# A token mixer, a routed expert layer and a gated MLP on one core: two instructions change places in the gate halves of the last stage

## The chip, the core and the metric

The kernel runs on one core of a Trainium2 chip. A core has a matrix engine (TensorE, PE in the profile; its loads of the stationary operand are PEld), a vector engine (VectorE, DVE), a scalar engine (ScalarE, ACT), a general engine (GpSimd, POOL) and an engine that only issues transfers (SyncE, SP). Each runs its own list of instructions in order; between engines only semaphores order the work. The metric is the time of one execution on the device, in microseconds (us).

## The reference

Three layers follow one another; the change lies in the third, a gated MLP over 1536 tokens with 512 features and 1536 hidden units.

```python
def _moe2_ref(x, w_gate, w_val, w_out) -> np.ndarray:
    g = x @ w_gate
    silu = g * (1.0 / (1.0 + np.exp(-g)))
    val = x @ w_val
    return (silu * val @ w_out).astype(np.float32)

def reference(**kwargs):
    ...
    attn_out = _attn_ref(**attn_kwargs)
    B, H, S, D = attn_out.shape
    x = np.ascontiguousarray(attn_out.transpose(0, 2, 1, 3)).reshape(B * S, H * D)
    x = _moe_ref(x=x, **moe_kwargs)
    return _moe2_ref(x=x, **moe2_kwargs)
```

`_attn_ref` is attention in a window of 16 tokens and over block summaries, `_moe_ref` sends each token to one of eight experts.

## The kernel before

Every product of float32 matrices is made of three matmuls of split operands: each operand is a high part, rounded to a 32-bit format that the matrix engine reads faster, and a low part, the rest; high by high, high by low and low by high are summed. "Cast" below is the copy on ACT that makes a high part, "low part" the subtraction on DVE that makes the rest. A low part can only be made once its cast is there.

The MLP works on three blocks of 512 tokens. Block 0 goes first, chunk by chunk of 128 hidden units. Blocks 1 and 2 go together, two chunks (a **pair**, `g` = 0 to 5) at a time, in a scheme of seven products instead of eight. A pair has two **halves**: `h` = 2g makes the gate values of the pair, `h` = 2g+1 its `w_val` values. A half is seven products (`product(h, n)`), each of six matmuls of 128x128 by 128x512 (lines L1022 to L1024, twice). They are issued in the order 0, 5, 1, 4, 6, 2, 3 of their numbers in the scheme, and share four PSUM banks: product 0 fills bank 0, product 5 bank 1, product 1 adds to bank 0, products 4 and 6 fill banks 2 and 3, products 2 and 3 add to banks 2 and 3. In the order of issue they are called first to seventh product here.

Before product 1 may add to bank 0, ACT must have copied product 0 out of it (L1356, into `first_sum`, semaphore `first_copied`). DVE then adds the second product to that copy (L1895, `first_summed`); after the fourth product it makes `third_sum` (L1906, `third_summed`) out of bank 2, and the sixth product, which adds to that bank, waits for it. Then come `c22` (L1917), `c12` (L1925) and `c21` (L1929). In a gate half ACT takes the sigmoids of the four results and POOL or DVE multiply them in; in a value half the four activations are multiplied by the four results. What belongs to token block 1, two pieces of h per pair, is split at once and goes into the output product: `pair_high` (L1350) and `pair_low` (L1884) split the piece `act11` in the middle of the value half; the last piece, `act21`, is ready only after the seventh product (L1932, `h21_ready`). PE multiplies the pair's two pieces with `w_out` after the seven products of the **next** gate half (`out_pair`). What belongs to token block 2 is kept (`late`) for the end.

In between, ACT and DVE split the weights of the next half: `wop_hi_plain` (L1302, L1303), `wop_hi_sums` (L1307) and `wop_lo` (L1854), and POOL makes their sums (`w_sums`, L627 to L632). The sigmoid of `act11` in a gate half writes over the buffer that the first piece of the pair before was split from, and waits until both pieces of that pair are split (`pair_split`).

In the profile `first_sum`, `third_sum` and `c22` are parts of the tile `raw`, `c12`, `c21`, `act11` and `act22` parts of `part_sums`, `act12` and `act21` parts of `sg`. Nothing plans the order: each engine's list is the order of the code.

Of the kernel before, what the change touches and what calls it, by code (L numbers as in the profile page):

```python
# [64 lines left out]
PAIRS = FC // 2  # L65
# [61 lines left out]
def build(nc, q, k, v, modality_id, w_gate, modality_bias, w1, w2, w_up, w_val, w_out,  # L127
          t_ident, t_att, t_small, out):
    ctx = ExitStack()
    with ctx:  # L130
# [9 lines left out]
        def sem(name):  # L140
            return ctx.enter_context(nc.semaphore(name))
# [121 lines left out]
        act11, act22, act12, act21 = part_sums[:, 2, :], part_sums[:, 3, :], sg[:, 0, :], sg[:, 1, :]  # L263
# [70 lines left out]
        pair_sig, pair_silu, late_ready, h21_ready = sem("pair_sig"), sem("pair_silu"), sem("late_ready"), sem("h21_ready")  # L334
# [6 lines left out]
        def wait(eng, s, n):  # L341

            if not isinstance(n, int) or n > 0:
                eng.wait_ge(s, n)
# [713 lines left out]
        def _(act):  # L1058
# [238 lines left out]
            def wop_hi_plain(h):  # L1297
                act.wait_ge(rw_in[h % 2], 16 * (h // 2 + 1))
                if h == 0:
                    act.wait_ge(xop_split, NOP)  # L1300
                first = rw[:, h % 2, :, 0:P].rearrange("p (o k) f -> p o k f", k=2)
                nc.scalar.copy(wops[h % 2][:, 0:2, 0, :].rearrange("p o (k f) -> p o k f", k=2), first).then_inc(wop_hi_ready, 1)  # L1302
                nc.scalar.copy(wops[h % 2][:, 2, 0, :].rearrange("p (k f) -> p k f", k=2), rw[:, h % 2, 2:4, P:2 * P]).then_inc(wop_hi_ready, 1)  # L1303

            def wop_hi_sums(h):
                act.wait_ge(w_summed, 4 * (h + 1))
                nc.scalar.copy(wops[h % 2][:, 3:NOP, 0, :], w_sums[:]).then_inc(wop_hi_ready, 1)  # L1307
# [31 lines left out]
            def pair_act(g, n, dst, src, landed, count):  # L1339
                act.wait_ge(landed, count)  # L1340
                if g > 0:
                    if n in (0, 3):
                        act.wait_ge(pair_split, 2 * g)
                    else:
                        act.wait_ge(late_ready, 2 * g)
                nc.scalar.activation(dst, src, ACT.Sigmoid).then_inc(pair_sig, 1)

            def pair_high(g, i, src, landed, count):
                act.wait_ge(landed, count)
                nc.scalar.copy(h2T[:, i, 0, :], src).then_inc(pair_hi, 1)  # L1350

            for h in range(HALVES):
                g, ready = h // 2, h > 0 and h + 1 < HALVES
                act.wait_ge(prod_done, NOP * h + 1)
                wait(act, c21_ready, h)
                nc.scalar.copy(first_sum, ps[:, 0, :]).then_inc(first_copied, 1)  # L1356
                if ready:
                    wop_hi_plain(h + 1)
                if h % 2 == 0:
                    pair_act(g, 0, act11, ps[:, 0, :], prod_done, NOP * h + 3)  # L1360
                else:
                    pair_high(g, 0, act11, c11_taken, h + 1)
                if ready:
                    wop_hi_sums(h + 1)
                if h % 2 == 0:
                    pair_act(g, 1, act22, c22, c22_ready, h + 1)
                    pair_act(g, 2, act12, c12, c12_ready, h + 1)
                    pair_act(g, 3, act21, c21, c21_ready, h + 1)
                elif g < PAIRS - 1:
                    pair_high(g, 1, act21, h21_ready, g + 1)  # L1370


            def late_high(chunks):
# [17 lines left out]
        def _(dve):  # L1391
# [451 lines left out]
            def wop_lo(h, n):  # L1843
                dve.wait_ge(wop_hi_ready, 3 * h + n + 1)
                slot = wops[h % 2]
                if n == 0:
                    hi, lo = (slot[:, 0:2, a, :].rearrange("p o (k f) -> p o k f", k=2) for a in range(2))
                    src = rw[:, h % 2, :, 0:P].rearrange("p (o k) f -> p o k f", k=2)
                elif n == 1:
                    hi, lo = (slot[:, 2, a, :].rearrange("p (k f) -> p k f", k=2) for a in range(2))  # L1850
                    src = rw[:, h % 2, 2:4, P:2 * P]
                else:
                    hi, lo, src = slot[:, 3:NOP, 0, :], slot[:, 3:NOP, 1, :], w_sums[:]
                V.tensor_tensor(lo, src, hi, ALU.subtract).then_inc(wop_split, 1)  # L1854
# [27 lines left out]
            def pair_low(g, i, src):  # L1882
                dve.wait_ge(pair_hi, 2 * g + i + 1)
                V.tensor_tensor(h2T[:, i, 1, :], src, h2T[:, i, 0, :], ALU.subtract).then_inc(pair_split, 1)  # L1884
# [6 lines left out]
            for h in range(HALVES):  # L1891
                g, ready = h // 2, h > 0 and h + 1 < HALVES
                dve.wait_ge(prod_done, NOP * h + 2)
                dve.wait_ge(first_copied, h + 1)
                V.tensor_tensor(first_sum, ps[:, 1, :], first_sum, ALU.add).then_inc(first_summed, 1)  # L1895
                if ready:
                    wop_lo(h + 1, 0)
                if h % 2 == 0:
                    dve.wait_ge(pair_sig, 4 * g + 1)
                else:  # L1900
                    dve.wait_ge(prod_done, NOP * h + 3)
                    dve.wait_ge(c11_taken, h)
                V.tensor_tensor(act11, act11, ps[:, 0, :], ALU.mult).then_inc(c11_taken, 1)
                dve.wait_ge(prod_done, NOP * h + 4)
                dve.wait_ge(first_summed, h + 1)
                V.tensor_tensor(third_sum, ps[:, 2, :], first_sum, ALU.add).then_inc(third_summed, 1)  # L1906
                if ready:
                    wop_lo(h + 1, 1)
                if h % 2 == 1:
                    pair_low(g, 0, act11)  # L1910
                dve.wait_ge(prod_done, NOP * h + 5)
                dve.wait_ge(third_summed, h + 1)
                if h % 2 == 1:
                    dve.wait_ge(pair_silu, 3 * g + 1)
                else:
                    wait(dve, late_ready, 2 * g - 1)
                V.tensor_tensor(c22, ps[:, 3, :], third_sum, ALU.add).then_inc(c22_ready, 1)  # L1917
                if ready:
                    wop_lo(h + 1, 2)
                dve.wait_ge(prod_done, NOP * h + 6)  # L1920
                if h % 2 == 1:
                    dve.wait_ge(pair_silu, 3 * g + 2)
                else:
                    wait(dve, late_ready, 2 * g)
                V.tensor_tensor(c12, ps[:, 2, :], first_sum, ALU.add).then_inc(c12_ready, 1)  # L1925
                dve.wait_ge(prod_done, NOP * (h + 1))
                if h % 2 == 1:
                    dve.wait_ge(pair_silu, 3 * (g + 1))
                V.tensor_tensor(c21, ps[:, 3, :], first_sum, ALU.add).then_inc(c21_ready, 1)  # L1929
                if h % 2 == 1:  # L1930
                    dve.wait_ge(c21_ready, h + 1)
                    V.tensor_tensor(act21, act21, c21, ALU.mult).then_inc(h21_ready, 1)  # L1932
                    if g < PAIRS - 1:
                        pair_low(g, 1, act21)

            late_low(range(1))
            pair_low(PAIRS - 1, 1, act21)
# [29 lines left out]
```

## Time and profile before

| | before |
|---|---|
| median of 3 runs | 599.68 us (598.64 to 600.15) |
| the profiled execution's own time | 596.56 us |
| its span, first to last instruction | 594.7 us |
| granted TensorE clock over the span | 0.997 |
| PE busy | 571.9 us, 96% |
| DVE busy | 329.0 us, 55% |
| ACT busy | 261.0 us, 44% |
| POOL busy | 185.7 us, 31% |

The seven-product stage lies at 403 to 549 us of the span. A PE row of the trace begins when a matmul is issued and carries a modelled end; matmuls overlap, so the distance from start to start is the pace.

### The profile page before, as it was taken

Reading aid. Unit: us, or ns where it says so; the run is one execution under the profiler, and the core shown is the slowest. Engines: PE = TensorE matmul, PEld = TensorE weight load, DVE = VectorE, ACT = ScalarE, POOL = GpSimd, SP = SyncE. Lnnn points to the kernel's source line nnn. Section 1 sums busy time; section 2 is a strip of 40 time slices with the busy share of each in tenths; the row PEclk is TensorE's granted clock in tenths of the full one; section 3 lists DMA queues with packets and bytes.
Section 4 is the critical chain, followed back from the end, with each engine's and each line's share of the span. In section 5 each row is a group of like instructions: output and inputs, shape, how many; then the busy total and the mean of one; then the engine's idle time right before and its main releaser. Section 6 shows DMA issues by size and latency. Waiting matters only on the chain.

```text
span 594.7 us, 9805 instructions
## 1 busy us (share of the span) xinstructions
PE 571.9 (96%) x2921; PEld 472.0 (79%) x2922; DVE 329.0 (55%) x823; ACT 261.0 (44%) x565; POOL 185.7 (31%) x196
## 2 busy tenths in 40 slices
PE   5899999899999999999999999999999999999996
PEld 3788888788888888888787888888787877878784
DVE  5766677769436551222356478854847547483700
ACT  4787877972245542112335554343333233231500
POOL 4552225104250002000004133215647575453311
PEclk9999999999999999999999999999999999999998
DMA  8975668523368642111166413413112111100100
GB/s 188 182 204 135 152 153 254 181 87 124 122 117 251 227 150 90 53 36 53 39 193 197 142 53 107 123 36 107 35 36 72 33 40 35 36 1 0 72 35 35
DMA packets 80875, 62.23 MB, mean 105 GB/s; under 512 B 46768, under 2 KB 65600, under 8 KB 80832
## 3 DMA queue, kind: packets, MB, share of 16 engines
q1 hardware_dynamic: 71664, 44.62, 27.9%
q10 hardware_dynamic: 6176, 8.67, 4.6%
q0 software_dynamic: 2992, 8.42, 3.8%
q8 instruction: 21, 0.34, 0.3%
q14 instruction: 22, 0.18, 0.1%
HBM read 49.62 MB, written 12.07 MB: 104 GB/s over the span
## 4 chain that ended last, share of the span: by engine, by line
PE 82%; ACT 5%; DVE 5%; DMA 3%; issue 3%; SPq 1%; ACTq 0%; POOLq 0%; POOL 0%; DVEq 0%
PE ps L1022 6%; PE ps L1024 6%; PE ps L1023 6%; PE ps L961 5%; PE ps L962 5%; PE ps L963 5%; PE ps L816 4%; PE ps L858 4%; PE ps L818 4%; PE ps L860 4%; PE ps L817 4%; PE ps L859 4%; PE ps L738 3%; PE ps L951 3%; PE ps L953 3%; PE ps L952 3%
## 5 line engine op out<-in xcount | busy, mean ns | idle before, releaser
L1022 PE MATMUL ps<-xops,wops 128*128 128x512 f32 x168 | 66.0, 393 | 3.8 <-ACT raw L1356 3.8
L1023 PE MATMUL ps<-xops,wops 128*128 128x512 f32 x168 | 65.4, 389 | 0.0
L1024 PE MATMUL ps<-xops,wops 128*128 128x512 f32 x168 | 65.4, 389 | 0.0
L597 POOL TENSOR_TENSOR x2in<-x2in,sorted__53 128x512 f32<-128x512 f32 x12 | 13.4, 1119 | 135.4 <-DMA x2in<-y_sorted 134.7
L1097 ACT ACTIVATE pr<-sm,smin 128x184 f32<-128x184 f32 x96 | 42.3, 444 | 7.4 <-DVE smin L1459 6.8
L858 PE MATMUL ps<-wx,hT 128*128 (+1 forms) x112 | 44.9, 401 | 0.7 <-DVE hT L1580 0.7
L816 PE MATMUL ps<-wx,xT 128*128 (+1 forms) x112 | 45.4, 405 | 0.0
L818 PE MATMUL ps<-wx,xT 128*128 (+1 forms) x112 | 43.9, 392 | 0.0
L860 PE MATMUL ps<-wx,hT 128*128 (+1 forms) x112 | 43.9, 392 | 0.0
L817 PE MATMUL ps<-wx,xT 128*128 (+1 forms) x112 | 43.8, 391 | 0.0
L859 PE MATMUL ps<-wx,hT 128*128 (+1 forms) x112 | 43.8, 391 | 0.0
L1157 ACT CAST hT<-ps 128x512 fp32r<-128x512 f32 x28 | 15.2, 590 | 64.5 <-PE ps L835 64.4
L738 PE MATMUL ps<-kT,qT 128*128 128x368 f32 x96 | 41.2, 512 | 0.8 <-DVE qT L1627 0.6
L1022 PEld LDWEIGHTS ps<-xops,wops 128*128 128x128 f32 x168 | 31.5, 188 | 12.4 <-ACT raw L1356 5.9
L1024 PEld LDWEIGHTS ps<-xops,wops 128*128 128x128 f32 x168 | 31.5, 188 | 6.6
L1023 PEld LDWEIGHTS ps<-xops,wops 128*128 128x128 f32 x168 | 31.5, 188 | 6.4
L1088 ACT COPY pT<-ps 128x512 f32<-128x512 f32 (+2 forms) x51 | 28.5, 559 | 18.1 <-PE ps L758 15.3
L961 PE MATMUL ps<-wo,h2T 128*128 128x512 f32 x88 | 34.7, 395 | 0.2 <-DVE h2T L1884 0.2
L951 PE MATMUL ps<-x2T,wr 128*128 128x512 f32 x88 | 34.6, 394 | 0.0
L953 PE MATMUL ps<-x2T,wr 128*128 128x512 f32 x88 | 34.3, 390 | 0.0
L963 PE MATMUL ps<-wo,h2T 128*128 128x512 f32 x88 | 34.3, 390 | 0.0
L962 PE MATMUL ps<-wo,h2T 128*128 128x512 f32 x88 | 34.3, 390 | 0.0
(277 smaller groups left out, 1413.4 us busy)
## 6 DMA issues: line engine op xcount, KB each, us to landing
raw<-in_moe_w_dram SPq DMA_DIRECT2D x24, 512.0 KB, 5.4
xin<-x_in_slots ACTq DMA_DIRECT2D x16, 256.0 KB, 2.7
y_sorted<-ysb ACTq DMA_DIRECT2D x14, 256.0 KB, 2.0
vm<-in_v_dram SPq DMA_DIRECT2D x16, 192.0 KB, 3.8
raw<-in_moe_w_gate_dram SPq DMA_DIRECT2D x12, 256.0 KB, 3.1
raw<-in_moe_w_val_dram SPq DMA_DIRECT2D x12, 256.0 KB, 3.3
raw<-in_moe_w_out_dram SPq DMA_DIRECT2D x12, 256.0 KB, 3.8
x2in<-y_sorted SPq DMA_DIRECT2D x12, 256.0 KB, 3.5
```

The costliest lines, as they stand in the source:

```text
L816: mm(o_, xh, hi, start=(c == 0), stop=False)
L817: mm(o_, xh, lo, start=False, stop=False)
L818: last = mm(o_, xl, hi, start=False, stop=(c == KD - 1))
L858: mm(y, hh, hi, start=(c == 0), stop=False)
L859: mm(y, hh, lo, start=False, stop=False)
L860: last = mm(y, hl, hi, start=False, stop=(c == KF - 1))
L961: mm(o, hh, hi, start=first, stop=False)
L962: mm(o, hh, lo, start=False, stop=False)
L963: last = mm(o, hl, hi, start=False, stop=end)
L1022: mm(o, wh, xh, start=(fresh and kk == 0), stop=False, skip_group_check=True)
L1023: mm(o, wh, xl, start=False, stop=False, skip_group_check=True)
L1024: last = mm(o, wl, xh, start=False, stop=(ends and kk == 1), skip_group_check=True)
```

## The change

In a gate half from the second pair on, ACT now copies the first product out before it casts the last piece of h of the pair before, and DVE adds the second product before it makes that piece's low part. Up to now both stood at the end of the value half, ahead of them. The sixth pair's last piece is split behind the loop, as before.

```diff
@@ scalar engine
                 act.wait_ge(prod_done, NOP * h + 1)
                 wait(act, c21_ready, h)
                 nc.scalar.copy(first_sum, ps[:, 0, :]).then_inc(first_copied, 1)
+                if h % 2 == 0 and g > 0:
+                    pair_high(g - 1, 1, act21, h21_ready, g)
                 if ready:
                     wop_hi_plain(h + 1)
                 if h % 2 == 0:
...
                     pair_act(g, 3, act21, c21, c21_ready, h + 1)
-                elif g < PAIRS - 1:
-                    pair_high(g, 1, act21, h21_ready, g + 1)
...
@@ vector engine
                 V.tensor_tensor(first_sum, ps[:, 1, :], first_sum, ALU.add).then_inc(first_summed, 1)
+                if h % 2 == 0 and g > 0:
+                    pair_low(g - 1, 1, act21)
                 if ready:
                     wop_lo(h + 1, 0)
...
                     V.tensor_tensor(act21, act21, c21, ALU.mult).then_inc(h21_ready, 1)
-                    if g < PAIRS - 1:
-                        pair_low(g, 1, act21)
```

On ACT, at the border of two pairs (`h2T` from `sg` is the cast of the last piece, `raw` from `ps` the copy of the first product, `wops` the next half's weights), the order before and now differs by this piece:

```order
 L1350 CAST h2T<-part_sums 128x512
 L1307 CAST wops_113<-w_sums 128x4x256
+L1356 COPY raw_112<-ps 128x512
 L1350 CAST h2T<-sg 128x512
-L1356 COPY raw_112<-ps 128x512
 L1302 CAST wops_114<-rw 128x2x256
 L1303 CAST wops_114<-rw 128x256
```

The copy moved up by one place, past the cast, five times in all.

On DVE, at the same border, these rows stood before, from `c21` (L1929) and the last piece (L1932) to `third_sum` (L1906):

```order
908 L1929 TENSOR_TENSOR part_sums<-ps,raw_112 128x512
909 L1932 TENSOR_TENSOR sg<-sg,part_sums 128x512
910 L1884 TENSOR_TENSOR h2T<-sg,h2T 128x512
911 L1895 TENSOR_TENSOR raw_112<-ps,raw_112 128x512
912 L1854 TENSOR_TENSOR wops_114<-rw,wops_114 128x2x256
913 L1903 TENSOR_TENSOR part_sums<-part_sums,ps 128x512
914 L1906 TENSOR_TENSOR raw_112<-ps,raw_112 128x512
```

and these stand there now (the numbers of the lines behind the edit are two higher):

```order
908 L1931 TENSOR_TENSOR part_sums<-ps,raw_112 128x512
909 L1934 TENSOR_TENSOR sg<-sg,part_sums 128x512
910 L1895 TENSOR_TENSOR raw_112<-ps,raw_112 128x512
911 L1884 TENSOR_TENSOR h2T<-sg,h2T 128x512
912 L1854 TENSOR_TENSOR wops_114<-rw,wops_114 128x2x256
913 L1905 TENSOR_TENSOR part_sums<-part_sums,ps 128x512
914 L1908 TENSOR_TENSOR raw_112<-ps,raw_112 128x512
```

The sum of the second product and the low part of the last piece changed places; the lists of PE, POOL and SP are the same.

## Rows read from the trace of the kernel before

**Rows 1.** The page, busy time of each engine, share and instructions.
```profile
PE 571.9 (96%) x2921; PEld 472.0 (79%) x2922; DVE 329.0 (55%) x823; ACT 261.0 (44%) x565; POOL 185.7 (31%) x196
```

**Rows 2.** PE's waits, 350 to 595 us: who for whom, total us, times, longest.
```profile
PE ps L1022 <- ACT raw L1356: 3.8, 5, 0.8
PE ps L961 <- DVE h2T L1884: 0.2, 1, 0.2
```

**Rows 3.** Timeline at the first border (start, us, engine, line, idle before and releaser).
```profile
423.06 1.30 POOL L641 TENSOR_TENSOR late<-sg,part_sums 128x512 f32<-128x512 f32 x1
...
423.35 1.55 DVE L1932 TENSOR_TENSOR sg<-sg,part_sums 128x512 f32<-128x512 f32 x1
423.56 0.39 PE L1024 MATMUL ps<-xops,wops 128*128 128x512 f32 x1
...
424.92 0.39 PE L1024 MATMUL ps<-xops,wops 128*128 128x512 f32 x1
424.93 0.62 ACT L1350 CAST h2T<-sg 128x512 fp32r<-128x512 f32 x1 [4.52 <-DVE sg L1932]
425.46 0.58 ACT L1356 COPY raw<-ps 128x512 f32<-128x512 f32 x1
425.46 0.72 POOL L628 TENSOR_TENSOR w_sums<-rw 128x256 f32<-128x256 f32 x1
425.58 1.14 DVE L1884 TENSOR_TENSOR h2T<-sg,h2T 128x512 fp32r<-128x512 f32 x1 [0.69 <-ACT h2T L1350]
...
426.09 0.50 PE L1022 MATMUL ps<-xops,wops 128*128 128x512 f32 x1 [0.78 <-ACT raw L1356]
...
426.25 1.08 POOL L630 TENSOR_TENSOR w_sums<-w_sums,rw 128x256 f32<-128x256 f32 x1
426.42 0.39 PE L1023 MATMUL ps<-xops,wops 128*128 128x512 f32 x1
...
426.65 0.68 DVE L1895 TENSOR_TENSOR raw<-ps,raw 128x512 f32<-128x512 f32 x1
...
427.25 0.68 DVE L1854 TENSOR_TENSOR wops<-rw,wops 128x512 fp32r<-128x512 f32 x1
...
427.41 1.11 POOL L632 TENSOR_TENSOR w_sums<-rw,w_sums 128x256 f32<-128x256 f32 x1
...
427.78 0.60 ACT L1346 ACTIVATE part_sums<-ps 128x512 f32<-128x512 f32 x1 [0.92 <-PE ps L1024]
...
428.41 0.69 DVE L1903 TENSOR_TENSOR part_sums<-part_sums,ps 128x512 f32<-128x512 f32 x1 [0.49 <-ACT part_sums L1346]
...
429.16 0.69 DVE L1906 TENSOR_TENSOR raw<-ps,raw 128x512 f32<-128x512 f32 x1
```

**Rows 4.** Timeline of PE at the last of the five borders.
```profile
527.05 0.39 PE L1024 MATMUL ps<-xops,wops 128*128 128x512 f32 x1
528.19 0.50 PE L1022 MATMUL ps<-xops,wops 128*128 128x512 f32 x1 [0.75 <-ACT raw L1356]
528.52 0.40 PE L1023 MATMUL ps<-xops,wops 128*128 128x512 f32 x1
```

**Rows 5.** Timeline in a value half: the first product's last matmul, then its copy.
```profile
439.61 0.39 PE L1024 MATMUL ps<-xops,wops 128*128 128x512 f32 x1
...
440.04 0.59 ACT L1356 COPY raw<-ps 128x512 f32<-128x512 f32 x1 [5.44 <-PE ps L1024]
```

**Rows 6.** Tile sg, 395 to 595 us: ns min/median/max, first and last start.
```profile
L1932 DVE TENSOR_TENSOR sg<-sg,part_sums x6: 692/1512/1548, 423.4 to 551.0; 128x512 f32<-128x512 f32 x6
...
L1884 DVE TENSOR_TENSOR h2T<-sg,h2T x6: 693/1138/1146, 425.6 to 552.4; 128x512 fp32r<-128x512 f32 x6
```

**Rows 7.** Timeline in that value half: POOL's last sum, ACT's cast of the sums.
```profile
438.51 0.74 POOL L632 TENSOR_TENSOR w_sums<-rw,w_sums 128x256 f32<-128x256 f32 x1
...
444.00 1.05 ACT L1307 CAST wops<-w_sums 128x1024 fp32r<-128x1024 f32 x1
```

## The prediction

> **What bounds the kernel now.** I read the page's busy times first: PE is busy in 96% of the span, every other engine in at most 55% [rows 1]. So only what PE waits for counts. The view of PE's waits over the whole last stage has two rows: five waits for the copy of a first product, 3.8 us together, and one wait of 0.2 us for a low part behind the loop [rows 2]. The five are those that the edit aims at: the edit touches five borders between pairs, and the copy runs twelve times, so at seven PE did not wait.
>
> The timeline at the first border shows how the wait comes about [rows 3]. The first product's last matmul starts at 423.56 and ends at 423.95. ACT could copy it then, but its list has the cast of the last piece first, and that waits for DVE's multiplication, which ends at 423.35 + 1.55 = 424.90. The cast starts at 424.93, the copy only at 425.46, and ends at 426.04. Meanwhile PE has issued the second product to its end (last matmul at 424.92) and stands until 426.09. In a value half nothing is ahead of the copy: it starts 0.04 us after the modelled end of the product's last matmul (439.61 + 0.39 = 440.00, copy at 440.04) [rows 5]. So it is the order on ACT, not the copy, that costs time.
>
> What a wait costs is more than its idle time, since matmuls overlap. The pace is (424.92 - 423.56) / 6 = 0.227 us from start to start. At the first border two steps take 426.42 - 424.92 = 1.50 us instead of 0.454: **1.05 us** lost [rows 3]. At the last border it is 528.52 - 527.05 = 1.47, so **1.02** [rows 4]; the other three are like the last, since the five waits of the view are 0.78 and about 0.75 each. Together 1.05 + 4 x 1.02 = **5.1 us**. The same rows give what a late release costs: after the copy's end at 426.04 PE is back in pace as if it had issued at 426.42 - 0.227 = 426.19, so a release has to come 0.15 us before an issue to cost nothing.
>
> **The change part by part.** It adds and removes no instruction and no transfer; two pairs of neighbours swap, five times.
>
> *The copy on ACT.* It can start at 423.95 + 0.04 = 423.99, with ACT idle from before (the cast's idle time is 4.52 us [rows 3]), and ends at 424.58. The third product is due at 424.92 + 0.227 = 425.15 and needs it by 425.00. It has 0.42 us to spare, and the wait goes: the 5.1 us.
>
> *The cast behind it.* It waits for 424.90 as before and starts at 424.93, when the copy has long ended. So on ACT nothing is later; the weights' casts behind it come 0.5 us earlier.
>
> *The sum on DVE.* It needs the copy and the second product, whose last matmul ends at 425.31; so it runs from 425.35 to 426.03 instead of from 426.65 [rows 3]. DVE is free then (its multiplication ended at 424.90).
>
> *The low part behind the sum.* This is the step that can cost something. DVE can begin it at 425.95 (DVE's rows follow one another at 0.60 us for a length of 0.68 [rows 3]), 0.37 us later than before. Behind it in DVE's list stand the first weights' low part (0.68 alone), the multiplication of `act11` (0.69) and `third_sum` (0.69). The last has a deadline: without the wait the sixth product is due 19 steps after 424.92, at 429.23, and needs `third_sum` by **429.08**. With a for the length of the low part and b for that of the weights' low part, consecutive rows overlapping by 0.08, `third_sum` ends at 425.95 + a - 0.08 + b - 0.08 + 0.61 + 0.69 = **427.09 + a + b**, so a + b up to 1.99 costs nothing. A second way to it goes over ACT: the sigmoid of `act11` waits for the low part too, then takes 0.60; with about 0.03 for each hand-over that gives 425.95 + a + 0.04 + 0.60 + 0.03 + 0.61 + 0.69 = 427.92 + a, free up to a = 1.16.
>
> How long are a and b? The low part takes 0.69 alone and 1.14 at the five borders, the multiplication ahead of it 0.69 alone and up to 1.55 [rows 6]. The timeline says why: both run while POOL runs, and each ends 0.54 us after the POOL instruction that was under way when it was issued. The multiplication: L641 ends at 423.06 + 1.30 = 424.36, DVE at 424.90. The low part: L628 ends at 425.46 + 0.72 = 426.18, DVE at 426.72 [rows 3]. Issued at 425.95, the low part still meets L628, and by this pattern ends at 426.72 as before: a = 0.77. The weights' low part, issued at 426.64, then meets L630, which itself was held up until 426.72 and ends at 427.33: b runs to 427.87, 1.23. So a + b = 2.00: a wait of 0.01 us, five times 0.05. From below (both alone, 0.69 and 0.68) there is no wait; from above (both as long as the longest row, 1.55) 1.11 per border, 5.6 in all. I take the pattern, since both rows that show it do so to 0.01 us.
>
> The Trainium skill, page "SBUF — State Buffer", section "Who interferes with whom", says that a DVE instruction with two inputs in SBUF and a GpSimd instruction that reads SBUF exclude each other for the whole of an instruction, whoever starts first. The trace agrees, with the two ends 0.54 us behind POOL's; by that rule, too, the two low parts are the DVE instructions at risk and the sum of the second product, which reads PSUM, is not. It would give the same 0.05 us, and it speaks against putting a low part later where POOL is busy.
>
> *What is late next.* The low part's result goes to the output product behind the seven products of the gate half, over 5 us later. `c22` and the sums behind it wait for products, so they come earlier with PE.
>
> **The sum.** 5.1 - 0.05, rounded: 5.1 us less. The profiled execution takes 596.56 us, so the same execution after would take 591.5, its span 589.6 instead of 594.7. It is 3.1 us below the median of the three runs and 2.1 below their lowest; against the median the forecast is 599.68 - 5.1 = **594.6 us**.
>
> **The rivals.**
>
> *The wait moves to the sixth product.* If POOL holds up both low parts by as much as it did at the first place (a = b = 1.14), a + b = 2.28 and PE waits 0.29 us per border: 1.5 us back, gain 3.6, 596.1 us. For it: POOL is busy from 423.06 to 428.52 with hardly a gap. Against it: the row of the weights' low part shows 0.68 with POOL at work beside it [rows 3]. Chance 0.11.
>
> *The same mechanism, on the other side.* The gain is gone at a + b = 3.0, and the kernel is slower by 0.3% at 3.4, that is with both low parts as long as 1.7: PE would then stand before the sixth product for over 1.02 us, some 1.4, and the time would be 599.68 - 5.1 + 7 = 601.6. Rows of this shape end at 1.55, and POOL's instructions here are 0.7 to 1.3 long. Chance 0.03.
>
> *The gain is taken back later in the pair.* A pair would be 1.02 us shorter, so whatever doesn't follow PE must have that much to spare. Weights and their sums are the only such chain: in the value half POOL's last sum ends at 439.25, and ACT takes it up at 444.00 [rows 7]; 4.8 us to spare. If it were the bound after all, no change: 599.7. Chance 0.03.
>
> *The edit doesn't do what it says.* The copy also waits for `c21` of the half before, which reads the buffer it writes; it would then start late all the same. But DVE had gone on to its multiplication at 423.35, ahead of 423.95 [rows 3]. Time 599.7, chance 0.02.
>
> **How the numbers follow.** The forecast has 0.81, the rivals 0.11, 0.03, 0.03 and 0.02. A measurement can tell about 0.3%, 1.8 us, from no change. The forecast and the first rival are faster by more (5.1 and 3.6 us): 0.92; the third and fourth rival are within it: 0.05; the second is slower: 0.03. The range goes down to 593.1, which is the whole 5.1 us and 1.5 us for the spread of the runs (598.64 to 600.15), and up to 597.1, the first rival with 1.0 of it. What lies beyond are the rivals without a gain and the tails.
>
> **What the profile of the changed kernel would show.** No wait of PE for the copy; five copies at the borders 0.04 us behind the first product, the casts unchanged in length. Pairs 1.02 us shorter (24.5 us from one border to the next in place of 25.5, 527.05 - 424.92 being four of them). The low part at 0.7 to 0.8 us, the weights' low part behind it at up to 1.2, and PE's wait for `third_sum` (L1908) absent or a few hundredths. The forecast is wrong if a row "PE waits for DVE, L1908" of more than 1 us stands there, or if the pairs have kept 25.5 us.

## The result and the profile after

| | before | after |
|---|---|---|
| median of 6 runs | 599.12 us (598.01 to 600.15) | 593.68 us (592.81 to 596.03) |
| ratio of the runs, 95% interval | | 0.9899 (0.9870 to 0.9929) |
| the profiled execution's own time | 596.56 us | 593.24 us |
| its span | 594.7 us | 591.4 us |
| first matmul of the seven-product stage | 403.37 | 405.14 |
| from there to the end of the span | 191.33 us | 186.26 us |

The kernel is faster by 5.4 us in the medians, by 1.0% in the ratio, which is 6.1 us of 599.12. The two traces give the stage of the edit 191.33 - 186.26 = **5.07 us** less; the forecast of the sum was 5.1 less 0.05. The first matmuls of the stage, before and after:

```profile
403.37 0.39 PE L1022 MATMUL ps<-xops,wops 128*128 128x512 f32 x1
```

```profile
405.14 0.39 PE L1022 MATMUL ps<-xops,wops 128*128 128x512 f32 x1
```

The two spans differ by only 3.3 us, since the stages ahead of it happened to take 1.8 us longer in the trace of after; so the 591.5 us forecast for the profiled execution became 593.24. The forecast median (594.6) is 0.9 us above the measured one. The measured ratio, on the median of before's six runs, gives 593.07 us, a few hundredths below the range's lower edge of 593.1. Of the executions reported below one counts as slow, the one that e4's trace shows (605.50 us); the ratio there leaves it out.

PE's waits in the last stage (398 to 595 us) are down to one row, against two in [rows 2]:

```profile
PE ps L961 <- DVE h2T L1884: 0.2, 1, 0.2
```

What is left of a wait shows on the weight loads, which run a step ahead of the matmuls:

```profile
PEld ps L961 <- DVE h2T L1884: 0.6, 1, 0.6
PEld ps L1022 <- DVE raw L1908: 0.5, 3, 0.2
```

The second row is the sixth product waiting for `third_sum`: three waits, 0.2 us at the longest, of which the matmuls feel almost nothing.

The timeline at the first border, which answers to [rows 3] (1.77 us later in the clock of this execution: the multiplication of the last piece starts at 425.12 in place of 423.35):

```profile
425.12 1.55 DVE L1934 TENSOR_TENSOR sg<-sg,part_sums 128x512 f32<-128x512 f32 x1
...
425.33 0.39 PE L1024 MATMUL ps<-xops,wops 128*128 128x512 f32 x1
...
425.76 0.59 ACT L1356 COPY raw<-ps 128x512 f32<-128x512 f32 x1 [3.57 <-PE ps L1024]
...
426.69 0.39 PE L1024 MATMUL ps<-xops,wops 128*128 128x512 f32 x1
426.70 0.62 ACT L1350 CAST h2T<-sg 128x512 fp32r<-128x512 f32 x1 [0.36 <-DVE sg L1934]
...
426.92 0.39 PE L1022 MATMUL ps<-xops,wops 128*128 128x512 f32 x1
...
427.12 0.69 DVE L1895 TENSOR_TENSOR raw<-ps,raw 128x512 f32<-128x512 f32 x1 [0.45 <-PE ps L1024]
...
427.23 0.74 POOL L628 TENSOR_TENSOR w_sums<-rw 128x256 f32<-128x256 f32 x1
...
427.73 0.79 DVE L1884 TENSOR_TENSOR h2T<-sg,h2T 128x512 fp32r<-128x512 f32 x1
...
428.05 1.07 POOL L630 TENSOR_TENSOR w_sums<-w_sums,rw 128x256 f32<-128x256 f32 x1
...
428.44 1.23 DVE L1854 TENSOR_TENSOR wops<-rw,wops 128x512 fp32r<-128x512 f32 x1
...
428.61 0.60 ACT L1346 ACTIVATE part_sums<-ps 128x512 f32<-128x512 f32 x1 [0.46 <-DVE h2T L1884]
...
430.19 0.68 DVE L1908 TENSOR_TENSOR raw<-ps,raw 128x512 f32<-128x512 f32 x1
...
431.00 0.42 PE L1022 MATMUL ps<-xops,wops 128*128 128x512 f32 x1
431.26 0.39 PE L1023 MATMUL ps<-xops,wops 128*128 128x512 f32 x1
...
524.76 0.39 PE L1024 MATMUL ps<-xops,wops 128*128 128x512 f32 x1
```

The copy starts 0.04 us behind the modelled end of the first product (425.33 + 0.39 = 425.72), and the third product is issued at 426.92 without a break. The low part takes 0.79 us and the weights' low part behind it 1.23. `third_sum` ends at 430.87, and the sixth product, issued at 431.00, is at pace but for one step of 0.26 in place of 0.227: 0.03 us. From the start of the second product's last matmul at the first border to that at the last (the row at 524.76) it is 524.76 - 426.69 = 98.07 us, 24.52 a pair; before it was 25.53.

### The profile page after: what moved, and what is told of

It is laid out like the page before. It is cut to its first block, busy times and chain, and to the rows that moved or that the text cites. A ratio compares the mean times of both kernels' runs of the same rounds, so it can differ in the third digit from the quotient of the medians.

```text
span 591.4 us, 9805 instructions
## 1 busy us (share of the span) xinstructions
PE 571.4 (97%) x2921; PEld 472.1 (80%) x2922; DVE 329.3 (56%) x823; ACT 261.5 (44%) x565; POOL 187.2 (32%) x196
## 4 chain that ended last, share of the span: by engine, by line
PE 86%; ACT 4%; DVE 3%; issue 3%; DMA 2%; SPq 1%; ACTq 1%; POOLq 0%; POOL 0%; DVEq 0%
PE ps L1022 6%; PE ps L1024 6%; PE ps L1023 6%; PE ps L961 5%; PE ps L963 5%; PE ps L962 5%; PE ps L858 4%; PE ps L860 4%; PE ps L859 4%; PE ps L816 4%; PE ps L818 4%; PE ps L817 4%; PE ps L738 3%; PE ps L953 3%; PE ps L951 3%; PE ps L952 3%
## 5 line engine op out<-in xcount | busy, mean ns | idle before, releaser
L816 PE MATMUL ps<-wx,xT 128*128 (+1 forms) x112 | 45.4, 405 | 0.0
L961 PE MATMUL ps<-wo,h2T 128*128 128x512 f32 x88 | 34.8, 395 | 0.2 <-DVE h2T L1884 0.2
L951 PE MATMUL ps<-x2T,wr 128*128 128x512 f32 x88 | 34.6, 393 | 0.0
L953 PE MATMUL ps<-x2T,wr 128*128 128x512 f32 x88 | 34.3, 390 | 0.0
L963 PE MATMUL ps<-wo,h2T 128*128 128x512 f32 x88 | 34.3, 390 | 0.0
L952 PE MATMUL ps<-x2T,wr 128*128 128x512 f32 x88 | 34.3, 390 | 0.0
```

Of the source, the lines that this page charges most:

```text
L816: mm(o_, xh, hi, start=(c == 0), stop=False)
L961: mm(o, hh, hi, start=first, stop=False)
L963: last = mm(o, hl, hi, start=False, stop=end)
```

## The experiments

Each was timed beside the kernel before on one chip. "Stage" is the time from the first matmul of the seven-product stage to the end of the span, in the run's own trace: it is free of what the stages ahead do.

**The change again (e0_again).** No edit.

> The changed kernel once more, unaltered. Theory (the gain is the five waits for the copy, 5.07 us of the seven-product stage, and whatever the whole time moves beyond that is the spread of the stages ahead of it): ratio 0.9915, the stage (first product to the end of the span) within 0.1 us of 186.3 us, and the stages ahead of it anywhere from 403 to 406 us. Rival (the edit also moves something ahead of the stage, or the gain is 6 us as the first ratio of 0.990 said): ratio at or below 0.990 again, and stages ahead of the stage that are shorter than before's 403.4 us.

| | ratio, 95% interval | first matmul of the stage | stage |
|---|---|---|---|
| after, first trace | 0.9899 (0.9870 to 0.9929) | 405.14 | 186.26 us |
| e0_again | 0.9923 (0.9889 to 0.9956) | 409.70 | 186.20 us |

The stage has the length of the first trace, and it begins 4.6 us later. The rival's ratio of 0.990 or less did not come back, though the interval still reaches down to 0.9889, and the stages ahead are not shorter than before's. The start lies 3.7 us outside the 403 to 406 us that the theory allowed: those stages vary more than was thought.

**The kernel before again (e6_before_again).** No edit; one execution.

> The kernel before once more, unaltered, for a second trace of it. Theory (the whole time of a run is set by the stages ahead of the seven-product stage, which differ from execution to execution; the trace of before was an early one): the stage is again 191.3 us long to 0.1, with five waits of about 1.02 us, while its start lies elsewhere than at 403.4, between 403 and 410 us. Rival (the stage itself varies, and the 5.07 us between the two first traces are chance): its length differs by more than 0.3 us.

The stage begins at 407.71, is 599.0 - 407.71 = 191.29 us long and has the five waits again:

```profile
PE ps L1022 <- ACT raw L1356: 3.8, 5, 0.8
PE ps L961 <- DVE h2T L1884: 0.2, 1, 0.2
```

The stage repeats to 0.04 us; its start moved by 4.3 us with the same program.

**The copy alone (e1_copy_only).** DVE keeps its old order.

```diff
@@ vector engine, against the changed kernel
-                if h % 2 == 0 and g > 0:
-                    pair_low(g - 1, 1, act21)
...
                     V.tensor_tensor(act21, act21, c21, ALU.mult).then_inc(h21_ready, 1)
+                    if g < PAIRS - 1:
+                        pair_low(g, 1, act21)
```

> The change on ACT alone: the copy ahead of the cast, DVE's order as before. Theory (the copy was what PE waited for; the sum of the second product was not on the path): the waits for L1356 go; the low part ends at its old place, the sum 0.6 us behind it, third_sum about 0.07 us past its deadline, so 0.1 us of wait at the sixth product per border; gain 4.7 us of the 5.1, ratio 0.992. Rival (the sum on DVE has to move too, since third_sum and the sixth product hang on it): a wait of 0.5 us or more before the sixth product at each border, gain below 2.5 us.

Ratio 0.9909 (0.9879 to 0.9939), stage 593.3 - 406.65 = 186.65 us: 4.68 us of gain. PE has no row of waits but the one behind the loop. At the first border `third_sum` (L1906) comes as late as foreseen:

```profile
429.95 0.68 DVE L1895 TENSOR_TENSOR raw<-ps,raw 128x512 f32<-128x512 f32 x1
...
430.55 0.68 DVE L1854 TENSOR_TENSOR wops<-rw,wops 128x512 fp32r<-128x512 f32 x1
...
431.74 0.68 DVE L1906 TENSOR_TENSOR raw<-ps,raw 128x512 f32<-128x512 f32 x1
...
432.49 0.49 PE L1022 MATMUL ps<-xops,wops 128*128 128x512 f32 x1
...
432.82 0.40 PE L1023 MATMUL ps<-xops,wops 128*128 128x512 f32 x1
```

The sixth product's first step takes 0.33 us in place of 0.227 at this border and 0.27 at the four others, 0.3 us in all, where 0.1 per border was expected. The rival, a wait of 0.5 us there, is out: the swap on ACT is nearly all of the gain.

**The sum alone (e2_sum_only).** ACT keeps its old order.

```diff
@@ scalar engine, against the changed kernel
-                if h % 2 == 0 and g > 0:
-                    pair_high(g - 1, 1, act21, h21_ready, g)
...
                     pair_act(g, 3, act21, c21, c21_ready, h + 1)
+                elif g < PAIRS - 1:
+                    pair_high(g, 1, act21, h21_ready, g + 1)
```

> The change on DVE alone: the sum of the second product ahead of the low part, ACT's order as before. Theory: nothing is won, the copy still ends 0.9 us after its deadline, five waits for L1356 of 0.75 us idle, ratio 1.000; the low part moves behind the sum, which waits for the late copy, so third_sum ends about 0.1 us later than before with 0.4 us to spare. Rival (DVE's order is part of the gain): waits for L1356 shorter, or a ratio of 0.997 or less.

Ratio 1.0014 (0.9989 to 1.0038), stage 598.7 - 407.38 = 191.32 us, and the old row:

```profile
PE ps L1022 <- ACT raw L1356: 3.7, 5, 0.8
```

Nothing is won by DVE's swap alone. On top of ACT's it is worth 186.65 - 186.23 = 0.42 us (186.23 being the mean of the two traces of the change).

**The low part one place later (e3_low_later).**

```diff
@@ vector engine, against the changed kernel
-                if h % 2 == 0 and g > 0:
-                    pair_low(g - 1, 1, act21)
                 if ready:
                     wop_lo(h + 1, 0)
+                if h % 2 == 0 and g > 0:
+                    pair_low(g - 1, 1, act21)
```

> The changed kernel with the low part one place later still on DVE, behind the first low part of the weights. It tests the price of a late low part: the sigmoid of act11 waits for it, so by the way over ACT third_sum ends 1.97 us behind the low part. Theory: the weights' low part waits for its cast and for POOL's L628 and ends near 426.7 in the old kernel's clock, the low part is then held up by POOL's L630 and ends near 427.9, third_sum near 429.8, 0.75 us past the deadline; PE waits before the sixth product at each border, 3.7 us in all, gain 1.4 us, ratio 0.998. Rival (the low part's place does not matter within the half, since its result is used 5 us later): no new wait, ratio 0.9915 as the change.

Ratio 0.9992 (0.9969 to 1.0015), stage 597.9 - 407.24 = 190.66 us: 0.7 us of gain are left. The wait has moved to the sixth product:

```profile
PE ps L1022 <- DVE raw L1908: 3.0, 5, 0.6
```

and the timeline at the first border shows the chain:

```profile
430.17 1.12 POOL L630 TENSOR_TENSOR w_sums<-w_sums,rw 128x256 f32<-128x256 f32 x1
430.61 1.23 DVE L1884 TENSOR_TENSOR h2T<-sg,h2T 128x512 fp32r<-128x512 f32 x1
...
431.93 0.60 ACT L1346 ACTIVATE part_sums<-ps 128x512 f32<-128x512 f32 x1 [1.66 <-PE ps L1024]
...
433.16 0.68 DVE L1908 TENSOR_TENSOR raw<-ps,raw 128x512 f32<-128x512 f32 x1
```

From the low part's end (431.84) to that of `third_sum` (433.84) it is 2.00 us; the working had 1.97. The low part was held up by L630 as expected. PE lost 0.91 us at the first border and 0.86 at the others, 4.4 in all, where 3.7 was expected: the mechanism holds and the size was short by a sixth, since `third_sum` ended 0.89 us past its deadline in place of the 0.75 worked out (433.84 is 429.97 in the clock of before, the deadline 429.08). One place in DVE's list thus decides between all of the gain and almost none.

**Why the cast was late (e4_late_behind).** The kernel before, with one wait on POOL ahead of the second late product.

```diff
@@ POOL, against the kernel before
                 else:
                     gate_late(g, 0, act22, c22, 2 * g + 1)
+                    pool.wait_ge(h21_ready, g + 1)
                     gate_late(g, 1, act12, c12, 2 * g)
```

> The kernel before, with one wait more on POOL: the second late product of a pair waits until DVE has multiplied the last piece. It asks why the cast was late in the first place. Theory (that multiplication is held up by POOL's late product, 1.5 us instead of 0.69; the cast and so the copy inherit it): the multiplication falls to 0.7 to 0.8 us, the copy ends about 0.8 us earlier, the wait for L1356 falls from 1.02 to about 0.2 us per border, gain 3.5 to 4.3 us, ratio 0.993 to 0.994. Rival (the multiplication is slow by its own, or the POOL wait pushes the sums of the weights so late that something else waits): the multiplication stays at 1.5 us and the ratio at 1.000, or a new wait of PE for the weights appears.

Ratio 0.9960 (0.9937 to 0.9983). The rows of the tile `sg` in the last stage (line numbers one higher):

```profile
L1933 DVE TENSOR_TENSOR sg<-sg,part_sums x6: 691/692/693, 435.4 to 559.0; 128x512 f32<-128x512 f32 x6
...
L1885 DVE TENSOR_TENSOR h2T<-sg,h2T x6: 1228/1229/1604, 436.8 to 560.4; 128x512 fp32r<-128x512 f32 x6
```

The multiplication takes 0.69 us at all six places, against 1.5 in [rows 6]: POOL's late product had held it up. Each border then costs 0.21 us (two steps of 0.32 and 0.34 in place of 0.454) instead of 1.02, so 4.1 us were won at the borders, as the theory has it:

```profile
437.00 0.39 PE L1025 MATMUL ps<-xops,wops 128*128 128x512 f32 x1
437.32 0.50 PE L1023 MATMUL ps<-xops,wops 128*128 128x512 f32 x1
437.66 0.40 PE L1024 MATMUL ps<-xops,wops 128*128 128x512 f32 x1
```

But behind the loop, where POOL was no trouble before, the last low part now waits for the displaced late product (its 1.60 us is the longest of the row), and PE for it:

```profile
PE ps L962 <- DVE h2T L1885: 1.1, 1, 1.1
```

That takes 0.9 us back and leaves 3.2; the stage's own length, 603.7 - 415.47 = 188.23 us, gives 3.1, and with the waits taken off it is as long as before's (185.8 us in both). The ratio expected, 0.993 to 0.994, was missed. This wait, which I had not foreseen at that place, accounts for 0.0015 of it; 3.1 us would be a ratio of 0.995, and what is left to 0.9960 lies within the interval.

**The changed kernel with narrow sums on POOL (e5_sums_narrow).**

```diff
@@ POOL, against the changed kernel, in sum_w
+                if h % 2 and h > 1:
+                    a11, a12, a21, a22 = (a[:, :, 0:8] for a in (a11, a12, a21, a22))
+                    s1, s2, s3, s4 = (s[:, :, 0:8] for s in (s1, s2, s3, s4))
                 G.tensor_tensor(s1, a21, a22, ALU.add).then_inc(w_summed, 1)
```

> The changed kernel; it leaves out most of POOL's four sums for the value halves' weights (8 of 128 columns are summed), so POOL is hardly at work while DVE makes the two low parts. Theory (the two low parts are held up by those sums): the low part of the last piece stays near 0.7 us and the weights' low part falls from 1.23 to about 0.7, third_sum ends about 0.3 us earlier at the borders; no change of time, since PE waited for neither: ratio 0.9915. Rival (the weights' low part is 1.23 us for another reason, or the changed kernel still loses time to POOL): 1.23 stays, or a further 1 us or more is gained.

Ratio 0.9892 (0.9865 to 0.9919), stage 593.4 - 407.31 = 186.09 us, 0.1 to 0.2 less than the change, hardly more than the 0.1 to which a stage repeats. DVE at the first border (line numbers three higher):

```profile
429.88 0.68 DVE L1887 TENSOR_TENSOR h2T<-sg,h2T 128x512 fp32r<-128x512 f32 x1
430.48 0.68 DVE L1857 TENSOR_TENSOR wops<-rw,wops 128x512 fp32r<-128x512 f32 x1
```

Both low parts run at their own length once POOL is done early, so it was POOL's sums that held up the weights' low part for 1.23 us. All that this can cost the changed kernel is the 0.1 to 0.2 us. No further microsecond hides there, so that rival is out too.

**The remaining wait (e7_late_between).** PE does the first kept chunk of token block 2 between the last pair's two pieces.

```diff
@@ PE, against the changed kernel
-            out_pair(PAIRS - 1)
...
+            out_pair(PAIRS - 1, (0,))
             pe.wait_ge(c11_taken, HALVES)
             pe.wait_ge(first_summed, HALVES)
+            late_first(range(1))
+            out_pair(PAIRS - 1, (1,))
+            late_first(range(1, FC))
```

> The changed kernel, and PE takes the first kept chunk of token block 2 (six matmuls, 1.36 us) between the last pair's two pieces, where it still waits for the last low part. Theory: that low part comes 0.34 us too late for its place, the six matmuls cover it, the wait behind the loop goes and the stage falls by 0.44 us, to 185.8; ratio to before 0.991, which the timing can't tell from the change. Rival (the kept chunk's own low part is not there in time, or the banks stand in the way): a new wait at the first of these matmuls, stage at 186.2 or above.

Ratio 0.9903 (0.9868 to 0.9939), stage 594.2 - 408.38 = 185.82 us, and no row of waits of PE is left in it. The stage falls by 186.23 - 185.82 = 0.41 us, where 0.44 were worked out; the timing alone could not have shown it.

## Why the prediction was right or wrong

*The cause of the waits* was right: order on ACT. The swap of copy and cast alone takes 4.68 us off the stage, that of sum and low part alone nothing.

*The 5.1 us* were right: 5.07 in the first pair of traces, 191.29 - 186.20 = 5.09 in the second. Two extra terms made the sum exact: the slow step after a release, and the 0.15 us by which a release must lead. With the idle time of the view of waits alone it would have been 3.8.

*The low part behind the sum* was right to a few hundredths. Moved by 1.77 us, the forecast had the copy's start at 425.76 (measured 425.76), the low part's at 427.72 (427.73) and its length 0.77 (0.79), the weights' low part's length 1.23 (1.23), and the end of `third_sum` at 430.86 (430.87). So the first rival's condition, a + b = 2.28, did not arise: 0.79 + 1.23 = 2.02 against a free 1.99. What the prediction held against that rival did not last, though: the weights' low part, 0.68 us beside POOL in the trace of before, took 1.23, as the pattern had it. e3 shows that the danger was real, though: with the low part one place later the gain is all but gone. The other side's rival, the same mechanism beyond 3.0, would have needed more than that.

*The rule of the Trainium skill* (page "SBUF — State Buffer", section "Who interferes with whom": exclusion for a whole instruction, first come) is borne out by e4 and e5: take POOL's instruction away from the place, and DVE's falls from 1.51 to 0.69 and from 1.23 to 0.68. The turn-taking of the two low parts is the trace's own: L630, issued at 428.05 while the first ran, ended at 429.12, and the weights' low part behind it at 429.67.

*What failed is the last step, the range.* "The whole 5.1 us and 1.5 us for the spread of the runs (598.64 to 600.15)" was sized from three runs. Set against 594.6, the 593.07 us of the measured ratio are 1.5 us too low: 0.6 of it because six runs put the kernel before at 599.12 instead of 599.68, and about 1.0 because the ratio gives a gain of 6.05 us, where the stage gained 5.07. That uses up the whole allowance and a few hundredths more; with the 0.9923 of e0 the same kernel would have stood at 594.5, well inside the range, so, as far as these runs tell, it was chance on which side of the edge it fell. Three runs were too few: in later comparisons the kernel before ran from 597.60 to 604.41 in 34 executions, the changed one from 592.56 to 600.82 in 12. The stage of the edit is not where that comes from, since its length repeats to 0.1 us; its start lay between 403.37 and 409.70 in nine traces, and at 415.47 in e4's. The trace of before that I had shows the earliest of these starts, so its 596.56 us was a short execution; a wider allowance would have been due for that reason alone. The ratio of 0.9899, with which the lower edge is just passed, came back as 0.9923 with the same kernel; 1 - 5.07/599.12 = 0.9915 lies in the interval of both. That the true gain is larger than the stage's 5.07 us is neither shown nor excluded by these runs.

What stays open is what moves the start of the stage. The two traces of before put most of it in the expert stage: from its first to its last matmul of L816 it took 163.3 us in the first and 167.2 in the second. The two traces of the change put it elsewhere: of the 4.6 us between them 3.4 lie behind that last matmul, where PE waited 2.3 us for one low part of token block 0 (L1868) in place of 0.4. So it has no single place, and no experiment went into it.

## What to carry to other kernels

In an engine's list, put the instruction that a busy engine waits for ahead of one that waits for something else, even if the latter was ready "first" in the logic of the algorithm. Before moving the other one back, work out the deadline of everything behind it: here 0.03 us were missing at one border, and one place further 4.4 us would have gone. And judge a gain of one stage by that stage's length in the trace: it repeated to 0.1 us where whole executions spread over some 7.

## What the runs showed of the hardware that was not expected

The end of a DVE instruction held up by POOL can be told to 0.02 us: for 128x512 f32 with both inputs in SBUF it came 0.54 us behind the end of POOL's instruction at the two places of [rows 3], and 0.55 behind it in e3 (L630 ends at 431.29, the low part at 431.84). DVE's sums out of PSUM stayed at 0.68 to 0.69 us beside the same POOL instructions (L1895 beside L630 in [rows 3], and beside L627 and L628 in the trace of after).
